# Slot logits with phi stationary, overflow maxima ahead of the branch, and dummy products in TensorE's waits

**Profile.** The page is one execution under the profiler, slowest core; times in us unless marked ns, Lnnn a source line. Parts: engine busy times, 40 slices in busy tenths (PEclk is TensorE's granted clock), DMA queues, the critical chain, the costliest instruction groups (busy, mean ns, idle before and its releaser), DMA issues.

```text
span 380.6 us, 9412 instructions
## 1 busy us (share of the span) xinstructions
PE 352.2 (93%) x3877; PEld 306.9 (81%) x3877; DVE 229.6 (60%) x517; ACT 155.9 (41%) x318; POOL 116.1 (30%) x139
## 2 busy tenths in 40 slices
PE   5899999999999999498999999999999999799970
PEld 5788888888888887368999999999999999354350
DVE  6666668577867868565556656565666571323170
ACT  1245345444544663215545444545464540112060
POOL 2886446648836944520002010110101020100000
PEclk9999999999999999978999999999999999779995
DMA  7799999879545610149979585454527469999158
GB/s 134 167 221 276 273 259 221 198 188 225 123 93 110 146 33 34 51 136 277 394 273 328 197 323 198 146 214 146 205 85 274 134 210 361 389 390 387 50 189 308
DMA packets 109259, 79.59 MB, mean 209 GB/s; under 512 B 78510, under 2 KB 102335, under 8 KB 109216
## 3 DMA queue, kind: packets, MB, share of 16 engines
q1 hardware_dynamic: 103360, 72.62, 63.3%
q10 hardware_dynamic: 3808, 3.67, 3.0%
q0 software_dynamic: 2048, 2.70, 2.0%
HBM read 68.15 MB, written 13.51 MB: 215 GB/s over the span
## 4 chain that ended last, share of the span: by engine, by line
PE 87%; DVE 6%; issue 2%; DMA 1%; ACT 1%; DVEq 0%; POOL 0%; SPq 0%; POOLq 0%; ACTq 0%
PE bank L1518 18%; PE bank L1555 17%; PE bank L1346 7%; PE bank L1371 5%; PE bank L1377 5%; PE bank L1282 3%; PE bank L1597 3%; PE bank L1366 3%; PE bank L1618 3%; PE bank L1273 3%; PE bank L1292 3%; PE bank L1314 3%; PE bank L1473 2%; PE bank L1303 2%; DVE home L1250 2%
## 5 line engine op out<-in xcount | busy, mean ns | idle before, releaser
L655 POOL DMA_INDIRECT slot_logits<-Lg,idu x16 | 15.3, 955 | 148.4 <-DVE Lg L1140 146.0
L1518 PE MATMUL bank<-xgTp_low,w1p_high 128*128 128x224 f32 x192 | 54.0, 281 | 1.6 <-DVE xgTp_low L1119 1.6
L1518 PE MATMUL bank<-xgTp_high,w1p_low 128*128 128x224 f32 x192 | 53.5, 278 | 0.0
L1518 PE MATMUL bank<-xgTp_high,w1p_high 128*128 128x224 f32 x192 | 53.4, 278 | 0.0
L1555 PE MATMUL bank<-hTp_high,w2p_low 128*128 128x224 f32 x192 | 53.4, 278 | 0.0
L1555 PE MATMUL bank<-hTp_low,w2p_high 128*128 128x224 f32 x192 | 52.7, 275 | 0.0
L1555 PE MATMUL bank<-hTp_high,w2p_high 128*128 128x224 f32 x192 | 52.5, 273 | 0.0
L1119 DVE TENSOR_TENSOR w2p_low<-w2s,w2p_high 128x1536 fp32r<-128x1536 f32 x16 | 28.1, 1754 | 32.2 <-ACT w2p_high L714 32.2
L1033 DVE TENSOR_TENSOR am<-bank,upper 128x512 f32<-128x512 f32 x48 | 30.9, 685 | 26.5 <-PE bank L1346 26.3
L1518 PEld LDWEIGHTS bank<-xgTp_low,w1p_high 128*128 128x128 f32 x192 | 37.6, 196 | 1.8 <-DVE xgTp_low L1119 1.8
L1518 PEld LDWEIGHTS bank<-xgTp_high,w1p_high 128*128 128x128 f32 x192 | 37.7, 196 | 0.0
(11 more groups left out here) (219 smaller groups left out, 720.4 us busy)
## 6 DMA issues: line engine op xcount, KB each, us to landing
w1s<-in_moe_w_dram SPq DMA_DIRECT2D x8, 1536.0 KB, 7.3
w2s<-in_moe_w_dram SPq DMA_DIRECT2D x8, 1536.0 KB, 6.7
home<-in_moe_w_dram SPq DMA_DIRECT2D x5, 1536.0 KB, 12.8
rin<-in_r_dram SPq DMA_DIRECT2D x24, 192.0 KB, 3.5
kin<-in_k_dram SPq DMA_DIRECT2D x24, 192.0 KB, 4.3
vin<-in_v_dram SPq DMA_DIRECT2D x24, 192.0 KB, 3.5
out_dram<-home SPq DMA_DIRECT2D x11, 384.0 KB, 4.2
w1s<-in_moe_w_dram SPq DMA_DIRECT2D x6, 512.0 KB, 5.0
```

What stands on the lines that cost most here:

```text
L655: g.indirect_dma_start(out=l_d, out_offset=bass.IndirectOffsetOnAxis(ap=idu[e % 2][j][0:n, :], axis=0), in_=Lg[0:n, j, e, :], in_offset=No ...
L1518: last = T.matmul(bank[2 + f // 2][:, (f % 2) * T1:(f % 2 + 1) * T1], w1p[part_w][:, kk, f * P:(f + 1) * P], xgTp[part_x][:, kk, :], start ...
```

**Old kernel.**

| | us |
|---|---|
| median of three runs | 380.37 (380.13 to 381.82) |
| the profiled execution: its own time | 382.31 |
| the profiled execution: its span | 380.6 |
| TensorE busy | 352.2 (93%) |
| VectorE busy | 229.6 (60%) |
| ScalarE busy | 155.9 (41%) |
| GpSimd busy | 116.1 (30%) |

**Task.**

```python
logits_s = xc @ w_gate; e_idx = argmax(logits_s, 1)      # only tokens with x @ w_skip > 0 are routed
for e in range(E):
    y[mask_e] = gate[mask_e] * (np.maximum(xc[mask_e] @ w1[e], 0) @ w2[e])
x = x + y
logits = x @ phi                                         # (3072, 32)
d = np.exp(logits - logits.max(0)); d /= d.sum(0) + 1e-9
slot_input = d.T @ x                                     # (32, 384), 4 slots for each expert
for e in range(E):
    slot_out[e] = np.maximum(slot_input[e] @ s_w1[e], 0) @ s_w2[e]
c = np.exp(logits - logits.max(1)); c /= c.sum(1) + 1e-9
out = c @ slot_out
```

**Change tried.** In the loop, phi becomes the stationary operand: three products, each in a column group of its own, give the logits' partial sums transposed (96 x 224); ScalarE copies them, and a product with the matrix `fold` adds the three parts and turns them back. Before the branch the unrouted maxima are made from the masked logits, the first 16 tiles ahead of the others, and the branch makes them again where it is taken. Dummy products are added or moved in five waits of TensorE. Two semaphores are merged into others, and the loop's waits for `lr_ready` move.

```diff
         def p_L(e, j):
-            of = bank[2 + j] if e == E - 1 else bank[j]
-            return of[0:(P, T1B)[j], DM:DM + NSL]
+            if e == E - 1:
+                return bank[2 + j][0:(P, T1B)[j], DM:DM + NSL]
+            at = (T1, 2 * P + T1)[j]
+            return bank[7][0:(P, T1B)[j], at:at + NSL]
...
+        p_parts = bank[7][0:KD * NSL, 2 * P:2 * P + T1]
...  # ScalarE, in the loop
+                    if q == 1 and e >= 1:
+                        act.wait_ge(lp_mm, e)
+                        nc.scalar.activation(lparts[:, :], p_parts, ACT.Copy).then_inc(lp_ready, 1)
                     act.wait_ge(h_mm, e * 4 + q + 1)
...  # VectorE, before the branch
             V.tensor_single_scalar(ov_flag[:, :], most[:, :], float(T1), ALU.is_gt).then_inc(flag_ready, 1)
+            V.sem_inc(masked, 1)
             mask(IN_LOOP + 1)
+            V.sem_inc(masked, 1)
+            for i in range(2):
+                dve.wait_ge(lmT_mm, i + 1)
+                n = (4, G4 - 4)[i] * P
+                last = V.tensor_reduce(m2[:, i:i + 1], bank[2 + i][:, 0:n], AX, ALU.max)
+            link(last)
+            link(V.tensor_tensor(M["0"][:, :], m2[:, 0:1], m2[:, 1:2], ALU.max))
+            V.tensor_scalar(ssb[:, 0:P], ident[:, :], M["0"][:, 0:1], None, ALU.mult).then_inc(m0_ready, 1)
             dve.wait_ge(flag_ready, 1)
...  # the same lines are removed behind the branch; VectorE, in the loop
                     if q == 1 and e >= 1:
-                        slot_logits(e - 1)
                         add_rows(e - 1, 0)
                         add_rows(e - 1, 1)
+                        slot_logits(e - 1)
...  # TensorE, before the branch
+            pe.wait_ge(masked, 1)
+            logit_tiles(range(4)).then_inc(lmT_mm, 1)
+            warm_up(3, p_b)
+            pe.wait_ge(masked, 2)
+            logit_tiles(range(4, G4)).then_inc(lmT_mm, 1)
+            warm_up(5, p_b)
+            pe.wait_ge(m0_ready, 1)
+            spread_max().then_inc(mb_mm, 1)
+            warm_up(5, p_b)
             pe.wait_ge(flag_ready, 1)
             overflow = pe.value_load(ov_flag[0:1, 0:1], min_val=0, max_val=1)
...  # behind the branch
-            pe.wait_ge(lm_ready, 1)
-            for g in range(G4):
-                last = T.transpose(bank[2 + g // 4][:, g % 4 * P:(g % 4 + 1) * P],
-                                   Lm[:, 4 * g:4 * g + 4, :].rearrange("p t s -> p (t s)"), ident[:, :])
-                if g in (3, G4 - 1):
-                    last.then_inc(lmT_mm, 1)
-            warm_up(WARM_SHORT, bank[5])          # WARM_SHORT = 3
-            pe.wait_ge(m0_ready, 1)
-            T.matmul(bank[4][:, 0:P], ones[:, :], ssb[:, 0:P], start=True, stop=True).then_inc(mb_mm, 1)
-            warm_up(WARM_SHORT, bank[5])
...
                 pe.wait_ge(yc_ready, 2 * e + 2)
+                for kk in range(KD):
+                    last = T.matmul(p_parts[NSL * kk:NSL * (kk + 1), :], wg[:, kk, NG:NG + NSL], yTs[:, kk, :],
+                                    start=True, stop=True, tile_position=(0, NSL * kk))
+                last.then_inc(lp_mm, 1)
                 back_T((2,)).then_inc(yb_mm, 1)
-                slot_L(e, range(KD)).then_inc(l_mm, 1)
+            def join_L(e):
+                pe.wait_ge(lp_ready, e + 1)
+                for j, n in ((0, P), (1, T1B)):
+                    last = T.matmul(p_L(e, j), lparts[:, j * P:j * P + n], fold[0:KD * NSL, 0:NSL], start=True, stop=True)
+                last.then_inc(l_mm, 1)
...  # in the loop over f of expert e
                     if f == 2 and e >= 1:
                         y_back(e - 1)
+                    if f == 3 and e >= 1:
+                        join_L(e - 1)
...  # behind the loop
             back_T((2,), last_third=True).then_inc(yb_mm, 1)
+            warm_up(1, bank[5])
             logits_T(1)
+            warm_up(3, bank[5])
             pe.wait_ge(m0_ready, 2)
...
             slot_sum(1, bank[6]).then_inc(S_mm, 1)
+            warm_up(3, bank[5])
             pe.wait_ge(ssb_ready, 1)
```

More of the change, by code:

```diff
@@ L67, in bass_linear_attention__top1_moe__soft_moe_kernel @@
     WARM = 8
-    WARM_SHORT = 3
     BLANK = 2
@@ L217, in bass_linear_attention__top1_moe__soft_moe_kernel @@
         dT = sb("dT", [P, T1])
+        lparts = sb("lparts", [KD * NSL, T1])
         dB = sb("dB", [P, 2, P])
@@ L252, in bass_linear_attention__top1_moe__soft_moe_kernel @@
         pool_const = sem("pool_const")
-        iota_ready = sem("iota_ready")
         w_small_in = sem("w_small_in")
@@ L299, in bass_linear_attention__top1_moe__soft_moe_kernel @@
         soft_in = [sem(f"soft_in{i}") for i in range(PLACES)]
-        blank_ready = sem("blank_ready")
         blank_st = sem("blank_st")
@@ L316, in bass_linear_attention__top1_moe__soft_moe_kernel @@
         lm_ready = sem("lm_ready")
+        masked = sem("masked")
         lmT_mm = sem("lmT_mm")
@@ L339, in bass_linear_attention__top1_moe__soft_moe_kernel @@
         y7_mm = sem("y7_mm")
+        lp_mm = sem("lp_mm")
+        lp_ready = sem("lp_ready")
         l_mm = sem("l_mm")
@@ L591, in _ @@
             iota("base", int(BIG), [[T1, E]], 0)
-            g.sem_inc(iota_ready, 1)
             const(g.memset(upper[:, :], 1.0))
@@ L736, in _ @@
             nc.scalar.activation(act_first[:, :], wT[:, :], ACT.Copy)
-            act.wait_ge(blank_ready, 1)
+            act.wait_ge(pads_ready, 2)
             copy_bT(0)
@@ L902, in _ @@
             link(V.memset(blank[:, 0:LC], 0.0))
-            V.memset(blank[:, IC:IC + 1], BIG).then_inc(blank_ready, 1)
+            V.memset(blank[:, IC:IC + 1], BIG).then_inc(pads_ready, 1)
             V.memset(big[:, :], BIG)
@@ L1077, in _ @@
                 wait_rows_out(dve)
+                dve.wait_ge(mb_mm, 1)
                 with dve.Fori(0, E) as e:
@@ L1097, in _ @@
                 dve.wait_ge(ov_done, 2 * E * NT + 1)
+                for i in range(2):
+                    dve.wait_ge(ov_xT_mm, 2 * E * NT + i + 1)
+                    n = (4, G4 - 4)[i] * P
+                    last = V.tensor_reduce(m2[:, i:i + 1], bank[2 + i][:, 0:n], AX, ALU.max)
+                last.then_inc(ov_done, 1)
+                dve.wait_ge(ov_done, 2 * E * NT + 2)
+                V.tensor_tensor(M["0"][:, :], m2[:, 0:1], m2[:, 1:2], ALU.max).then_inc(ov_done, 1)
+                dve.wait_ge(ov_done, 2 * E * NT + 3)
+                V.tensor_scalar(ssb[:, 0:P], ident[:, :], M["0"][:, 0:1], None, ALU.mult).then_inc(ov_y, 1)
+                dve.wait_ge(ov_l_mm, E * NT + 1)
                 dve.wait_ge(ov_w_in, 32 * (E + 1))
             V.sem_inc(lm_ready, 1)
[L1102 to L1108, removed]
             dve.wait_ge(mb_mm, 1)
@@ L1407, in rows_T, with logit_tiles, spread_max @@
                 last.then_inc(xgT_mm, 1)
+            def logit_tiles(gs):
+                for g in gs:
+                    last = T.transpose(bank[2 + g // 4][:, g % 4 * P:(g % 4 + 1) * P],
+                                       Lm[:, 4 * g:4 * g + 4, :].rearrange("p t s -> p (t s)"), ident[:, :])
+                return last
+            def spread_max():
+                return T.matmul(bank[4][:, 0:P], ones[:, :], ssb[:, 0:P], start=True, stop=True)
+            pe.wait_ge(masked, 1)
[7 more added lines that the diff above has]
+            warm_up(5, p_b)
             pe.wait_ge(flag_ready, 1)
@@ L1442, in _ @@
                         last.then_inc(ov_l_mm, 1)
-            pe.wait_ge(lm_ready, 1)
-            for g in range(G4):
-                last = T.transpose(bank[2 + g // 4][:, g % 4 * P:(g % 4 + 1) * P],
-                                   Lm[:, 4 * g:4 * g + 4, :].rearrange("p t s -> p (t s)"), ident[:, :])
-                if g in (3, G4 - 1):
-                    last.then_inc(lmT_mm, 1)
-            warm_up(WARM_SHORT, bank[5])
-            pe.wait_ge(m0_ready, 1)
-            T.matmul(bank[4][:, 0:P], ones[:, :], ssb[:, 0:P], start=True, stop=True).then_inc(mb_mm, 1)
-            warm_up(WARM_SHORT, bank[5])
+                pe.wait_ge(ov_done, 2 * E * NT + 1)
+                logit_tiles(range(4)).then_inc(ov_xT_mm, 1)
+                logit_tiles(range(4, G4)).then_inc(ov_xT_mm, 1)
+                pe.wait_ge(ov_y, E * NT + 1)
+                spread_max().then_inc(ov_l_mm, 1)
             for t in range(NT):
@@ L1509, in _ @@
             rows_T(0)
+            pe.wait_ge(consts_ready, 3)
             for e in range(E):
@@ L1524, in _ @@
                         y_back(e - 1)
+                    if f == 3 and e >= 1:
+                        join_L(e - 1)
+                if e >= MAX_AT:
+                    pe.wait_ge(lr_ready, 2 * e)
                 if e == MAX_AT:
```

**After the run.** New time over old: 0.9925, so faster.

| | before, us | after, us |
|---|---|---|
| median of six executions | 380.31 (380.08 to 381.82) | 377.98 (376.57 to 378.62) |
| ratio, with its 95% interval | | 0.9925 (0.9899 to 0.9951) |
| the profiled execution: its own time | 382.31 | 378.19 |
| the profiled execution: its span | 380.6 | 376.5 |

The change makes the kernel 2.3 us faster, 0.75%. The two traces differ by 4.1 us: the profiled execution of before lies 2.0 us above the median of its kernel, that of after 0.2 us above.

A forecast was written before the change was run, and what follows sets the result against it. The prediction took TensorE to bound the kernel before, in and behind the expert loop. From 380.4 us it took 1.6 for the loop, 2.4 behind it and 0 ahead: 376.4 us, range 373.6 to 379.4.

The forecast's parts named there:

- TensorE's clock behind the expert loop: Behind the loop: granted clock falls to 0.50 from about 328 us; the dummies fit their waits and should keep full clock.
- some 4 us won by the clock: Behind the loop: second slot sum, first two up products and fold products lose about 4 us to the fallen clock.
- The step that would give time back: Behind the loop: combine-weight exponent waits for reloaded logits (load 8.2 us), hidden copy of expert 3 behind it; 2.4 of 4 counted.
- In the loop the forecast was 1.6 us: Expert loop: shorter slot-logit products save 0.3 us in each of 7 experts, 2.1 us, less some 0.5 for switches.
- switches of product: Expert loop: one more switch of product per expert costs some 0.5 us in all.
- Ahead of the loop, where the forecast counted nothing: Before the loop: earlier transposes gain some 2 us; seven added dummies and the branch behind them take it back; 0 counted.
- The first dummies there ran at half clock, as feared: Before the loop: dummies had run at half clock, 1.28 us for three; the slower case had that clock stay.
- The forecast's reason why more could not be won: Before the loop: an earlier slot sum would wait for gathered rows, first load near 169.5 us, transposes at 170.78.
- The forecast's strongest way to a slower end: Half clock before the loop, fallen clock in the tail: slot sum 2 us later, tail dummies cost 1.5 us; near 382.3 us.

**Why the prediction was right, and where its terms were off.**

The forecast was 376.4 us, range 373.6 to 379.4; measured were 377.98. Its sum of 4.0 us fits the traces, which differ by 4.1, but that close fit is in part luck: the loop brought 0.7 us less than forecast, the stretch behind it 0.4 more and the stretch ahead of it 0.6 more, while the attention took 0.2 longer. For the medians, which differ by 2.3 us, the sum was 1.7 us too large.

The main cause, as forecast, is TensorE's clock behind the expert loop. Before, in a chain of short waits for the last logits and maxima, the granted clock fell to 0.50, the 1.2 GHz level, from about 328 us on, and the slot sum behind the loop (2.77 us against 1.5 after), the fold products and most of the first up products ran at half speed. Dummy products in those waits, seven in all, keep it at 1.00. With these seven alone in the kernel before, it took 377.78 us against 380.64, ratio 0.9903 (0.9876 to 0.9930), and the stretch behind the loop shrank from 56.6 to 53.9 us.

Behind the loop the forecast counted some 4 us won by the clock and 1.6 of them lost again, 2.4 in all: 4.0 us were won and 2.8 kept. The step that would give time back was right: the slot logits are reloaded from DRAM for the combine weights, ScalarE takes their exponent, and the copy of hidden values that TensorE needs stands behind it; the wait that they cause in the changed kernel is 1.0 us, where the forecast had 1.6. Moving the combine weights one soft expert later took that wait away, and the stretch from loop to end fell from 53.8 to 52.8 us.

In the loop the forecast was 1.6 us, from shorter products for the slot logits; 0.9 was measured, in the trace of the change and in that of the kernel with the new slot logits alone (139.08 us against 140.00 from the loop's first product to the slot sum of expert 7). The mechanism was right, the size was not. The estimate set twelve short instructions at 1.10 us against partial and joining products at about 0.8, and these did take 0.83; but it allowed only 0.07 us an expert for switches of product, while cutting the transposes back into two pieces cost 0.15 us, and the products themselves 0.04 more than estimated. Of the 0.31 us an expert 0.12 remained.

Ahead of the loop, where the forecast counted nothing, the trace of the change is 0.6 us shorter from the overflow flag to the loop's first product (12.90 us against 13.49). Three more traces with the new part have 13.14 to 13.25 there, four without it 13.25 to 13.55, so some 0.3 us is the likelier size. The first dummies there ran at half clock, as feared. The forecast's reason why more could not be won, that the gathered rows of expert 0 would release TensorE, held in the trace of the change, 0.1 us after the slot sum ahead of the loop; in the three others TensorE went on from that sum without a wait. In times, the part ahead of the loop alone could not be told from nothing (1.0016, 0.9995 to 1.0036).

What the sum missed is a draw at the loop's start. In some executions the clock also falls during the loop's first 72 products, which then take 9.9 us instead of 8.3. The trace that the forecast rested on had that fall, while five of the kernel's six executions were 1.8 to 2.2 us faster than the profiled one; the changed kernel's trace had it too, and its six executions lay in two groups some 1.6 us apart, four of them in the upper one. Where six dummies filled the 1.6 us wait ahead of these products, the medians were 380.58 us for the kernel before and 376.41 for the changed one, 4.2 us apart (some 3.7 by their ratios to the unaltered kernel). So the median's 2.3 us most likely understates the change by a draw that went against it. It isn't shown that the change makes this fall more likely: in the kernel before alone 1 of 6, 8 of 19 and 10 of 13 executions lay above 381.5 us in three sets, the last two on two different chips.

The forecast's strongest way to a slower end had two parts. The clock did stay at half for part of the stretch ahead of the loop; but behind the loop it did not fall, and the three dummies ahead of the fold products delayed these by no more than 0.05 us.

**What to carry to other kernels.**

Where a well-filled TensorE runs into a chain of short waits, compare the same product inside and behind the dense part (1.44 us against 2.77 here): the ratio tells whether the clock fell, and dummy products that end by the time the operands come can give it back (4.0 us here). Then look for the next transfer that doesn't move with it, since it caps the gain (2.8 of the 4.0 us were kept). And compare the profiled execution's own time with the median before summing its rows: 2.0 us between them were nearly as much as the change itself was measured to bring.

**What the runs showed of the hardware.**

A fall of the granted clock can be a matter of the execution. The changed kernel idled 1.64 us ahead of the loop and then had a mean clock of 0.83 over 72 products, which took 9.90 us; the same kernel with its combine weights moved one soft expert later, equal up to there, idled 1.64 us too and took 8.27 us at full clock. In that variant the clock had fallen earlier, in the last gate products of the attention, which took 2.71 us instead of 1.49. The Trainium skill, page "TensorE: Matmul & The Clock Gate", Part 1, says of a kernel's start that the number of slow products changes from run to run. These traces show the like in the middle of a kernel, with 8.27 and 9.90 us for the same 72 products.

Behind the loop the fall's size varied as well: in the kernel before the slot sum and the first up products took 2.77 and 4.71 us, in that kernel with dummies at the loop's start 2.27 and 4.01, at mean clocks of 0.50 and 0.58 against 0.64 and 0.68. What decides the draw at each place stays open.
